# Moving the gate computation and the first transposed products in a fused attention and token-mixing kernel

**Profiler page.** One profiled execution on the slowest core, in us unless ns is written; L12 is line 12 of the kernel. 1 busy time (PEld: TensorE's weight loads), 2 busy tenths in 40 slices (PEclk: granted clock), 3 DMA queues, 4 the chain that ended last, 5 costly groups with the idle time before them and its releaser, 6 DMA issues.

```text
span 605.8 us, 11637 instructions
## 1 busy us (share of the span) xinstructions
PE 558.7 (92%) x4469; PEld 474.6 (78%) x4469; DVE 348.4 (58%) x835; ACT 259.5 (43%) x768; POOL 124.8 (21%) x128
## 2 busy tenths in 40 slices
PE   6868799999999999999999999999999999999767
PEld 4546479999976679998976689998876689998545
DVE  0555477467687941457678841467678741444472
ACT  1555347254643552255644642255633551212342
POOL 2011228002222224002131143001131152000110
PEclk9887799999999999999999999999999999998989
DMA  5910034522100021431000021330000010000002
GB/s 142 306 23 21 1 104 106 128 50 50 24 2 1 1 80 26 103 70 31 21 0 3 1 79 45 85 79 22 21 2 0 19 62 1 0 2 1 1 0 79
DMA packets 73413, 27.13 MB, mean 45 GB/s; under 512 B 68624, under 2 KB 68624, under 8 KB 73360
## 3 DMA queue, kind: packets, MB, share of 16 engines
q1 hardware_dynamic: 70992, 22.70, 15.0%
q10 hardware_dynamic: 2368, 3.70, 1.7%
HBM read 21.67 MB, written 4.72 MB: 44 GB/s over the span
## 4 chain that ended last, share of the span: by engine, by line
PE 72%; DVE 13%; ACT 8%; issue 4%; POOL 2%; ACTq 1%; POOLq 0%; DVEq 0%
PE acc L1147 32%; PE wide L1147 14%; PE turned L1307 4%; PE wide L1231 3%; PE wide L1210 3%; PE turned L1251 3%; PE turned L1264 3%; PE turned L1173 2%; DVE xt L982 2%; PE acc L1422 2%; PE wide L1195 2%; ACT probs L777 2%; PE turned L1349 2%; DVE nmax L925 1%; DVE probs L956 1%
## 5 line engine op out<-in xcount | busy, mean ns | idle before, releaser
L708 POOL TENSOR_TENSOR probs<-probs,rec 96x768 f32<-96x768 f32 (+1 forms) x16 | 21.7, 1353 | 233.1 <-DVE rec L940 233.1
L777 ACT ACTIVATE probs<-wide,nmax 96x128 f32<-96x128 f32 (+1 forms) x176 | 61.4, 366 | 9.8 <-issue 6.2
L792 ACT ACTIVATE pt<-turned 128x384 f32<-128x384 f32 (+3 forms) x64 | 30.7, 480 | 76.8 <-PE turned L1251 40.3
L784 ACT ACTIVATE probs<-wide,nmax 128x128 f32<-128x128 f32 (+4 forms) x72 | 39.0, 552 | 51.5 <-DVE nmax L925 40.8
L717 POOL TENSOR_TENSOR probs<-probs,weight 128x128 f32<-128x128 f32 (+4 forms) x36 | 26.9, 767 | 155.8 <-DVE weight L963 155.8
L1147 PE MATMUL wide<-w_tok_hi,z_hi 128*128 128x288 f32 x216 | 46.8, 297 | 0.0
L1147 PE MATMUL wide<-w_tok_lo,z_hi 128*128 128x288 f32 x216 | 45.8, 293 | 0.0
L1147 PE MATMUL wide<-w_tok_hi,z_lo 128*128 128x288 f32 x216 | 45.8, 293 | 0.0
L925 DVE TENSOR_REDUCE nmax<-wide 128x1 f32<-128x128 f32 (+4 forms) x72 | 32.8, 511 | 16.4 <-PE wide L1236 16.4
L730 POOL TENSOR_TENSOR z_lo<-absf,z_hi 128x512 fp32r<-128x512 f32 x20 | 28.4, 1418 | 62.2 <-ACT z_hi L840 62.2
L1147 PE MATMUL acc<-xu_hi,w_ch_hi 128*128 128x288 f32 x128 | 39.2, 307 | 2.0 <-DVE xu_lo L1052 2.0
(11 more groups left out here) (170 smaller groups left out, 1478.3 us busy)
## 6 DMA issues: line engine op xcount, KB each, us to landing
raw_q<-in_q SPq DMA_DIRECT2D x32, 128.0 KB, 2.4
raw_k<-in_k SPq DMA_DIRECT2D x32, 128.0 KB, 2.5
out<-o_sb SPq DMA_DIRECT2D x16, 256.0 KB, 2.0
raw_v<-in_v SPq DMA_DIRECT2D x64, 31.5 KB
raw_v<-in_v SPq DMA_DIRECT2D x16, 120.0 KB
raw_r<-in_moe_w_tok_r ACTq DMA_DIRECT2D x1, 1152.0 KB, 9.0
stage<-in_moe_w_theta ACTq DMA_DIRECT2D x2, 512.0 KB, 5.1
raw_i<-in_moe_w_tok_i ACTq DMA_DIRECT2D x1, 1024.0 KB, 10.7
```

Of the source, the lines that this page charges most:

```text
L708: g.tensor_tensor(pr, pr, rec[0:rows, 1, 0:nt].unsqueeze(2).broadcast_to([rows, nt, w]), ALU.mult).then_inc(s["probs_pool"], 1)
L777: e = a.activation(probs[0:rows, hh, t * P:t * P + w], wide[slot][0:rows, t * P:t * P + w], ACT.Exp, bias=nmax[0:rows, hh, t:t + 1], accum ...
L784: e = a.activation(probs[:, hh, to0:to0 + n], wide[slot][:, at0:at0 + n], ACT.Exp, bias=nmax[:, hh, j:j + 1], accum_out=sums[:, hh, j:j + 1])
L792: ins = a.activation(dst, src, ACT.Copy)
```

**Starting point.**

| what | value |
|---|---|
| time, median of 3 | 607.55 us (605.36 to 607.73) |
| profiled execution | 607.55 us, span 605.8 us |
| TensorE busy | 558.7 us, 92% |
| VectorE busy | 348.4 us, 58% |
| ScalarE busy | 259.5 us, 43% |
| GpSimd busy | 124.8 us, 21% |
| mean granted TensorE clock | 0.975 |
| chain that ended last | TensorE 72%, VectorE 13%, ScalarE 8% |

**Computes.**

```python
# layer 1: q, k, v (4, 8, 576, 64); half of the heads local, half strided
scores = np.where(masks, scale * q @ k.T, -1e9); x = softmax(scores) @ v
# layer 2: x (4, 576, 512)
theta = x @ w_theta
y = w_tok_r @ (x * cos(theta)) + w_tok_i @ (x * sin(theta))
u = x + y
x = u + np.maximum(u @ w_ch, 0.0)
# layer 3
logits = x @ w_gate                      # (4, 576, 4)
topk, w = two largest experts per token, softmax of their logits
for e in range(4):                       # causal attention, 576 tokens, width 64
    a = softmax(causal(scale * (x @ wq[e]) @ (x @ wk[e]).T))
    out += [e in topk] * w_e * (a @ (x @ wv[e]) @ wo[e])
```

**Modification.** The rank chain moves from the first gap of slot 3 to the end of slot 2, and the gate chain from the third gap of slot 3 to its end. In the last slot, slot 9, the products of token tile 0 move from between the two halves of theta 4 to the start of the slot, ahead of the transposes of the last unit's probabilities, and theta 4 is one step. No computation is added or left out.

```diff
 FILL = [
     [channel(1), channel(2), x2(1) + halves("channel", 3)[:1], halves("channel", 3)[1:] + x2(2) + x2(3)],
     [v_of(0), v_of(1), v_of(2), v_of(3)],
-    [v_of(4), halves("qk", 0)[:1], halves("qk", 0)[1:]],
-
-    [halves("qk", 2)[:1] + [("rank",)], [("gexp",)] + halves("qk", 2)[1:], halves("qk", 1)[:1] + [("gate",)]],
+    [v_of(4), halves("qk", 0)[:1], halves("qk", 0)[1:], [("rank",)]],
+    [halves("qk", 2)[:1], [("gexp",)] + halves("qk", 2)[1:], halves("qk", 1)[:1], [("gate",)]],
     [halves("qk", 1)[1:], halves("qk", 3)[:1], halves("qk", 3)[1:]],
     theta_in_parts(0),
     theta_in_parts(1),
     theta_in_parts(2),
     theta_in_parts(3) + [[("trig", 0), ("trig", 1), ("trig", 2)] + out_of(0)],
-    [[], [("theta", NT - 1, 0, 2), ("products", 0), ("theta", NT - 1, 2, KC)],
-     at_once(out_of(1)) + [("done", "theta", NT - 1), ("products", 1)],
+    [[("products", 0)], theta(4), at_once(out_of(1)) + [("done", "theta", 4), ("products", 1)],
      [("split", 0)] + at_once(out_of(2, 3, 4))],
 ]
```

**Forecast.** TensorE, busy for 92% of the span, was taken to bound the kernel. Slot 9's loss less the gates' gain, over three batches, 3 x (1.0 - 0.25) = +2.2 us on 607.55, gave 609.3 us, range 606.5 to 612.0.

**Effect.** Run time went up by 0.95%.

The changed kernel takes 612.26 us (611.65 to 613.85, 5 runs) where the kernel before takes 607.58 us: a ratio of 1.0095, 95% interval 1.0073 to 1.0116. Measured once more on another occasion, the ratio was 1.0103 (1.0073 to 1.0132). The kernel is slower by about 1%, more than twice what was forecast.

A forecast was written before the change was run, and what follows sets the result against it.

The forecast's parts named there:

- A gain of at most 0.36 us from TensorE's two waits for the probabilities in slot 3: Slot 3, gates: TensorE waits 0.16 and 0.20 us for normalised probabilities; removing at most 0.36 us, counted as 0.2 to 0.3.
- The early chain stands ahead of a copy that frees a transpose buffer: Rank chain moved one slot earlier: standing ahead of that copy, it may cost 0.1 to 0.2 us of the gain.
- Slot 9 costs 1.0 us: Last slot: x takes one of two transpose buffers first, so TensorE waits some 1.6 us instead of 0.53; loss about 1.0 us.
- The prediction's strongest way to a slower time: Early rank chain also delays maxima and exponentials, costing half a microsecond: 3 x 1.5 = 4.5 us, kernel 612 us.
- The chance of 0.24 for a loss over 0.5%: Whole kernel: chance 0.24 of slower by over 0.5%, beside 0.70 within 0.5% and 0.06 faster by over 0.5%.

**Why the prediction was wrong.**

The main cause: the rank chain, seven small VectorE instructions, was moved to where GpSimd runs, and GpSimd's instructions held it. The prediction took its length, 1.78 us, from the old place, and said that the move might cost 0.1 to 0.2 us against up to 0.36 us gained. In the new place the chain begins right behind the reciprocals that release GpSimd's multiplication of the probabilities. Two of its 0.24 us comparisons took 1.18 and 1.32 us, each until a GpSimd instruction of 1.24 or 1.41 us was over. The chain took 3.75 us, the copy that frees a transpose buffer came late, and TensorE stood still for 1.98 us in each of three batches. With nothing changed but GpSimd's two instructions made short, a batch went from 136.59 to 134.66 us. With the chain moved ahead of the reciprocals that release GpSimd, it went to 134.36 us, against 134.26 before the change. The Trainium skill, SBUF — State Buffer, section "Who interferes with whom", says that VectorE and GpSimd share a pair of ports as an exclusive lock: a VectorE instruction with two SBUF inputs waits for the whole of a GpSimd instruction that reads SBUF and has begun, and so does a copy or tensor_scalar in a two-port mode. The trace agrees for two inputs: comparisons with both in SBUF were held (1.18 us) by GpSimd products that read SBUF. A tensor_scalar of five elements per partition was held too (1.11 us); the trace does not show its mode.

The trace of before already showed such a hold, in rows on which the prediction did not draw. VectorE and GpSimd of the kernel before, timeline:

```profile
177.83 2.18 DVE L956 TENSOR_SCALAR probs<-probs,rec,gate 128x128 f32<-128x128 f32 x3
...
186.67 1.06 DVE L956 TENSOR_SCALAR probs<-probs,rec,gate 128x128 f32<-128x128 f32 x3
...
178.35 1.45 POOL L723 TENSOR_TENSOR xu_lo<-xt,xu_hi 128x576 fp32r<-128x576 f32 x1 [4.07 <-ACT xu_hi L803]
```

The same three instructions take 2.18 us where GpSimd works from 178.35 to 179.80 and 1.06 us where it does not work. A group whose duration doubles from place to place is the sign to look for before a chain is moved.

The sum, point by point, in one batch:

- A gain of at most 0.36 us from TensorE's two waits for the probabilities in slot 3: too small. The waits shown as 0.16 and 0.20 us were worth 0.7 us. In the kernel with the rank chain ahead of the reciprocals, and so clear of GpSimd, the distance from the attention matmuls of slot 3 to the transposes behind them is 4.44 us (298.65 to 303.09) where it was 4.75 (164.81 to 169.56), and from there to the next transposes 3.09 us where it was 3.49, with the same TensorE work in them. A row of idle time counts from the modelled end of the last matmul. The matmuls ahead of the first wait last 0.29 us in the rows but follow each other every 0.13 us, so that stop costs about 0.16 us more than its row shows, which gives the 0.31 us read. For the second, worth 0.40 us by these distances, the same was not worked out.
- The early chain stands ahead of a copy that frees a transpose buffer and may cost 0.1 to 0.2 us: this is the step that failed. Its place in VectorE's order alone cost about 0.3 us (134.66 us for a batch with GpSimd made short, where one comparison is still held for 0.08 us, against 134.36 us with the chain ahead of the reciprocals), not far from the estimate; the hold by GpSimd, which the prediction did not mention, cost 1.93 us.
- Slot 9 costs 1.0 us, since the products of x, now first, hold a transpose buffer until VectorE is done with them: right in mechanism and nearly in size. TensorE waited 1.38 us, where 1.6 us was forecast and 0.53 us stood before, and the kernel before with this part of the change alone took 0.85 us more for a batch.
- The sum of a batch is then -0.7 + 0.3 + 1.93 + 0.86 = +2.4 us, and 2.33 was read. The 0.7 is read from distances; the other terms are differences of batch lengths. Forecast was 0.75, and there the working has two slips: a gain of at most 0.36 us less 0.1 to 0.2 us is 0.16 to 0.26 us and not 0.2 to 0.3, and 2.2 us on 607.55 us is 609.8 us and not 609.3. The measured 612.26 us lies above the range of 606.5 to 612.0 us either way. The three batches make 7.0 us (1.15%); the measured ratios, 1.0095 and 1.0103, lie below that, and both intervals reach it.
- The clock was not in the sum. Behind the wait of 1.98 us the granted clock sometimes fell to its lower level, and a batch took 1.4 to 1.5 us more. The windows of the changed kernel's first body batch:

```profile
156.00:159.00 3.00, 1.01 (x16) 0.71 (x12) 2.83 (x7) 0.49 (x1) 1.53 (x2) 1.00 0.10 23
159.00:162.00 3.00, 3.00 (x14) 2.84 (x14) 1.67 (x3) 2.34 (x14) 0.00 (x0) 0.56 0.02 5
```

TensorE is busy for 1.01 of 3 us, and then has a clock of 0.56 for 3 us. In the third batch TensorE was busy just as little behind the chain (1.02 of 3 us) and the clock stayed at 1.00. The fall came in one of three batches in both profiles of the changed kernel and in two of three with slot 9 put back; it came in none of the body's batches of the four kernels in which this wait is absent, nor before the change.

The prediction's strongest way to a slower time named 612 us, from an early rank chain that costs half a microsecond and also delays the maxima and exponentials behind it. The measured 612.26 us is near it, and the chain is the culprit, but that is luck: the half microsecond stood for the chain's plain length, and the hold that cost 1.93 us was in no term. The chance of 0.24 for a loss over 0.5% was given without it.

What stays open is why the whole times grew by less, 4.7 us and on the second occasion 5.3 us, than the three batches, 7.0 us and more. Both profiled executions of the changed kernel began their body sooner, at 116.09 and 117.23 us, than those of the other kernels, at 121.47 to 123.13 us. The steps ahead of the body are the same; between 20 and 30 us the granted clock was 1.00 in these two and 0.83 in the other six. With one or two profiles per kernel it can't be said whether the change has a part in that. Comparing whole executions at the same mean granted clock leaves part of this out, if roughly: at 0.986 the kernel before took 602.07, 602.63 and 602.92 us and the changed kernel 608.12, 609.12 and 609.81 us, which is 6.5 us apart in the mean and near the 7.0 us of the batches.

**What to carry to other kernels.**

The length of a chain of small VectorE instructions belongs to its place: before moving it, look at what GpSimd runs there, and above all at whether the instruction just ahead of the new place is the one that releases GpSimd. Put such a chain ahead of that release, not behind it; standing a few steps sooner was worth 2.2 us of a batch (136.59 against 134.36). When only one part of a long kernel is changed, compare the distance between two equal pieces of the chain, not the whole time alone: its spread from run to run (602.6 to 609.1 us for the kernel before) is larger than the effect.

**What the runs showed of the hardware.**

- Several VectorE instructions that met a running GpSimd instruction took until that one's end, whatever their own size: 80 elements per partition 1.18 and 1.32 us, five elements 1.11 us, a copy of two elements 1.27 us, against 0.24, 0.24, 0.17 and 0.16 us alone. The last of these, after the change:

```profile
303.07 1.25 POOL L706 TENSOR_TENSOR probs<-probs,rec 126x630 f32<-126x630 f32 x1 [7.49 <-DVE rec L938]
304.66 1.40 POOL L721 TENSOR_TENSOR xu_lo<-xt,xu_hi 128x576 fp32r<-128x576 f32 x1 [0.35 <-ACT xu_hi L801]
...
303.22 1.11 DVE L1110 TENSOR_SCALAR gden<-gden 128x5 f32<-128x5 f32 x1
304.81 1.27 DVE L1113 COPY gate_last<-gate 64x2 f32<-64x2 f32 x1
```

- Not everything is held. With the rank chain put back, a reciprocal of five elements kept its 0.19 us at 308.00, inside a GpSimd instruction that ran from 307.90 to 309.30; the tensor_tensor right behind it took 1.11 us, until that one's end. A maximum over scores in PSUM kept its 0.82 us at 162.63 in the kernel before, inside a GpSimd instruction that ran from 162.22 to 163.63.
- A stop of TensorE of 2 us was followed, in some batches and not in others, by a granted clock of about 0.55 over the next 3 us, at a price of 1.4 to 1.5 us.
